# A gated recurrence in chunks: base inverses on DVE through DRAM, fewer merges on PE, output formed transposed

### What is the reference?

```python
# B, H, S, D = 4, 8, 768, 48; q, k, v ~ 0.1 * randn; beta in 0.1 .. 0.4
k_n = k / (norm(k, axis=-1) + 1e-06)
state = zeros((B, H, D, D))
for t in range(S):
    kt, vt, bt = k_n[:, :, t], v[:, :, t], beta[:, :, t, None]
    y[:, :, t] = einsum('bhd,bhde->bhe', q[:, :, t], state)
    v_old = einsum('bhde,bhd->bhe', state, kt)
    state = state + bt[:, :, :, None] * einsum('bhd,bhe->bhde', kt, vt - v_old)
x = y.transpose(0, 2, 1, 3).reshape(B * S, H * D)          # 3072 x 384
h = x @ w_in; x = (h * tanh(softplus(h))) @ w_out          # d_ff 2048
P = exp(x @ w_gate - max); 8 rounds of row and column normalisation
out = sum over 8 experts e of P[:, e] * (relu(x @ w1[e]) @ w2[e])   # hidden 1024
```

### What was edited?

Three levels are left on PE (16, 32, 64), and T and Z of a level are one step with one eviction. The inverses of the 16x16 diagonal blocks come from DVE: SP stores the blocks of the negated Gram matrices to DRAM in 8 transfers, loads them back with one block per partition (8 blocks times 16 heads), DVE inverts by doubling from 1 to 16 along the free dimension, ACT casts, SP stores the inverse and its transpose in 16 transfers into f16 images of T and Z in DRAM, and loads the images (1 MB). beta is applied when the Gram matrices and U are evicted, not to copies of k and v. The output is formed transposed, in tiles of 32 columns of PE, so that B5 goes; its rows then lie in another order, which is made good where the dense phase loads w_in, in 17 transfers a piece. Two steps of a schedule are a half each (two of the four groups); the list of steps is unrolled for all slots. The third number of an entry says for which slot it works, seen from the running one. The diff, cut to its core:

```diff
+LEVELS = [16, 32, 64]
...
-    merge = ["T2"] + [(kind, i) for i in range(n) for kind in "XTZ"] + ["res", "corr"]
+    merge = [(kind, i) for i in range(len(LEVELS)) for kind in ("X", "TZ")] + [("res", 0), ("corr", 0)]
...
+        0: [("F1", 0, 1)],
+        1: [("F1", 1, 1)],
+        2: [("F2n", 0, 1)],
+        3: [("F2n", 1, 1)],
+        4: [("F2n", 2, 1)],
+        5: [("F2n", 3, 1), ("hop1", 0, 1)],
+        6: [("B2", 0, -1), ("RT", 0, 1), ("RT", 1, 1)],
+        7: [("B2", 1, -1)],
+        8: [("B3", 0, -1), ("RT", 2, 1), ("RT", 3, 1)],
+        9: [("B4", 0, -1), ("base", 0, 1)],
+        10: [("B3", 1, -1), ("base", 1, 1)],
+        11: [("B4", 1, -1), ("base", 2, 1), ("square", 0, 2)],
+        12: [("F2a", 0, 0), ("base", 3, 1), ("hop2", 0, 1), ("sum", 0, 2)],
+        13: [("F2a", 1, 0), ("root", 0, 2)],
+        14: [("F2a", 2, 0), ("B1", 0, 0), ("invert", 0, 2)],
+        15: [("F2a", 3, 0), ("B1", 1, 0), ("kn", 0, 2)],
     }
     out = []
-    for at, step in enumerate(merge):
-        out.append(("M", step))
-        out += [("O", x) for x in other.get(at, [])]
+    for i in range(2 * len(merge)):
+        step, half = divmod(i, 2)
+        out.append(("M", (merge[step], half), 0))
+        out += other.get(i, [])
...
+        def slots(merge, other):
+            for s in range(-AHEAD, NW + 1):
+                for name, i, ahead in SLOT:
+                    if 0 <= s + ahead < NW:
+                        if name == "M":
+                            merge(*i, s)
+                        else:
+                            other(name, i, s + ahead)
...
+                if name == "hop1":
+                    w = s % W
+                    sp.wait_ge(nAT_ready, G * (s + 1))
+                    for b in range(NB):
+                        sp.dma_start(hop_n[w][b].rearrange("h r c -> r h c"),
+                                     nAT[BS * b:BS * (b + 1), :, BS * b:BS * (b + 1)]).then_inc(hopped_n, 16)
+                    if s > 0:
+                        sp.wait_ge(base_done, s)
+                    sp.wait_ge(hopped_n, 16 * NB * (s + 1))
+                    sp.dma_start(base_in[:], hop_n[w].rearrange("b h r c -> (b h) (r c)")).then_inc(base_loaded, 16)
+                if name == "hop2":
+                    w = s % W
+                    sp.wait_ge(base_cast, s + 1)
+                    if s < W:
+                        sp.wait_ge(images_clear, 16 * W)
+                    else:
+                        sp.wait_ge(tz_loaded[w], 16 * (s // W))
+                    for b in range(NB):
+                        for z in range(2):
+                            sp.dma_start(hop_tz[w][b, :, z, :, BS * b:BS * (b + 1)].rearrange("r h c -> h r c"),
+                                         base_out[UH * b:UH * (b + 1), z]).then_inc(hopped_tz, 16)
+                    if s >= W:
+                        for g in range(G):
+                            sp.wait_ge(M_drained[g], m_count(s - W, ("corr", 0)))
+                    sp.wait_ge(hopped_tz, 32 * NB * (s + 1))
+                    sp.dma_start(TZ[w][:], hop_tz[w].rearrange("b r z h c -> (b r) z h c")).then_inc(tz_loaded[w], 16)
+                    if s > 0:
+                        load_q(s)
...
+            def merge(step, half, s):
+                kind, i = step
+                for g in groups(half):
+                    if kind == "TZ":
+                        act.wait_ge(M_filled[g], m_count(s, step))
+                        nc.scalar.copy(new_halves(i, TZ[s % W], g),
+                                       M_bank[g][:].rearrange("p (z q c) -> p z q c", z=2, c=LEVELS[i])).then_inc(M_drained[g], 1)
+                    if kind == "X" and i == NL - 1:
+                        act.wait_ge(M_filled[g], m_count(s, step))
+                        nc.scalar.copy(of_group(X[i], g)[P // 2:P, :, 0:P // 2],
+                                       M_bank[g][P // 2:P, 0:2 * P].rearrange("p (f c) -> p f c", f=4)).then_inc(M_drained[g], 1)
+                    if kind == "res":
+                        act.wait_ge(M_filled[g], m_count(s, step))
+                        nc.scalar.copy(of_group(E, g), bank4(M_bank[g])).then_inc(M_drained[g], 1)
...
+            def merge(step, half, s):
+                kind, i = step
+                for g in groups(half):
+                    if kind == "X" and i < NL - 1:
+                        dve.wait_ge(M_filled[g], m_count(s, step))
+                        nc.vector.tensor_tensor(split_cols(of_group(X[i], g), i, 0), merged(i, M_bank[g]),
+                                                split_cols(four(merge_mask[:, i, :]), i, 0), ALU.mult).then_inc(M_drained[g], 1)
+                    if kind == "corr":
+                        dve.wait_ge(M_filled[g], m_count(s, step))
+                        nc.vector.scalar_tensor_tensor(out=of_group(inv, g), in0=of_group(TZ[s % W][:, 1], g), scalar=2.0,
+                                                       in1=bank4(M_bank[g]), op0=ALU.mult, op1=ALU.add).then_inc(M_drained[g], 1)
+            def solve(part, s):
+                n = 1 << part
+                pairs = BS // (2 * n)
+                done = 12 * s
+                at = {1: 0, 2: 1, 4: 5, 8: 9}[n]
+                whole, into = base_in[:], base[:]
+                def view(t, offset, dims):
+                    return bass.AP(t.tensor, t.offset + offset, [t.ap[0]] + [list(x) for x in dims if x[1] > 1])
+                step = (2 * n * (BS + 1), pairs)
+                if n == 1:
+                    dve.wait_ge(base_loaded, 16 * (s + 1))
+                    if s > 0:
+                        dve.wait_ge(base_cast, s)
+                    nc.vector.tensor_copy(view(into, BS, [step]), view(whole, 1, [step])).then_inc(base_step, 1)
+                    return
+                cube = prod[:, 0:pairs * n ** 3]
+                square = half_sum[:, 0:pairs * n * n]
+                dve.wait_ge(base_step, done + at)
+                for q in range(pairs):
+                    skip = q * step[0]
+                    last = nc.vector.tensor_tensor(
+                        cube[:, q * n ** 3:(q + 1) * n ** 3].rearrange("p (t j r) -> p t j r", t=n, j=n),
+                        bass.AP(whole.tensor, whole.offset + skip + n, [whole.ap[0], [1, n], [0, n], [BS, n]]),
+                        bass.AP(into.tensor, into.offset + skip, [into.ap[0], [0, n], [1, n], [BS, n]]), ALU.mult)
+                last.then_inc(base_step, 1)
+                dve.wait_ge(base_step, done + at + 1)
+                nc.vector.tensor_reduce(square, cube.rearrange("p (x r) -> p x r", r=n), AX.X, ALU.add).then_inc(base_step, 1)
+                dve.wait_ge(base_step, done + at + 2)
+                for q in range(pairs):
+                    skip = q * step[0]
+                    half = square[:, q * n * n:(q + 1) * n * n]
+                    last = nc.vector.tensor_tensor(
+                        cube[:, q * n ** 3:(q + 1) * n ** 3].rearrange("p (t j r) -> p t j r", t=n, j=n),
+                        bass.AP(into.tensor, into.offset + skip + n * (BS + 1), [into.ap[0], [BS, n], [0, n], [1, n]]),
+                        bass.AP(half.tensor, half.offset, [half.ap[0], [0, n], [1, n], [n, n]]), ALU.mult)
+                last.then_inc(base_step, 1)
+                dve.wait_ge(base_step, done + at + 3)
+                for q in range(pairs):
+                    skip = q * step[0]
+                    last = nc.vector.tensor_reduce(
+                        bass.AP(into.tensor, into.offset + skip + n * BS, [into.ap[0], [BS, n], [1, n]]),
+                        cube[:, q * n ** 3:(q + 1) * n ** 3].rearrange("p (t j r) -> p t j r", t=n, j=n), AX.X, ALU.add)
+                last.then_inc(base_done if 2 * n == BS else base_step, 1)
...
+                if name == "F2n":
+                    if s > 0:
+                        dve.wait_ge(RT_ready, per_group(s - 1, i))
+                        dve.wait_ge(hopped_n, 16 * NB * s)
                     for b in range(2):
+                        dve.wait_ge(O_filled[b], o_count(b, "F2n", i, s))
+                        for a in range(2):
+                            h = 4 * i + 2 * a + b
+                            last = nc.vector.scalar_tensor_tensor(
+                                out=nAT[:, h, :], in0=O_bank[b][:, a * P:(a + 1) * P], scalar=beta_of(s)[:, h:h + 1],
+                                in1=nupper, op0=ALU.mult, op1=ALU.mult)
+                            if a == 1:
+                                last.then_inc(O_drained[b], 1)
+                    dve.wait_ge(O_drained[1], o_count(1, "F2n", i, s))
+                    dve.sem_inc(nAT_ready, 1)
+                if name == "base":
+                    solve(i, s)
...
+                        if kind == "X":
+                            last = mm(nc, merged(i, M_bank[g])[:, j], nt[:, j, :], split_cols(t, i, 0)[:, j])
+                        elif kind == "TZ":
```

(206 more changed lines are left out.)

503 lines of the change are left out of this document (174 added, 329 removed).

### What does the profiler show before the change?

One profiled execution on the slowest core, in us unless ns is written; L12 is line 12 of the kernel. 1 busy time (PEld: TensorE's weight loads), 2 busy tenths in 40 slices (PEclk: granted clock), 3 DMA queues, 4 the chain that ended last, 5 costly groups with the idle time before them and its releaser, 6 DMA issues.

```text
span 2573.7 us, 42037 instructions
## 1 busy us (share of the span) xinstructions
PE 2501.1 (97%) x16476; PEld 2233.1 (87%) x16476; DVE 1185.0 (46%) x2237; ACT 873.6 (34%) x1898; POOL 429.8 (17%) x350
## 2 busy tenths in 40 slices
PE   6989889989999989999999999999999999999999
PEld 5888888878888869899999998999999998999998
DVE  5766557678777744443333333333333333333332
ACT  5857557756666631111111111111111111111111
POOL 7665547300000011000000000000000000000100
PEclk8989779989999989999999999999999999999999
DMA  1110101020000000000000000000000000000001
GB/s 65 38 44 22 43 23 37 2 86 13 0 0 0 0 25 25 25 1 25 25 1 25 25 1 26 11 15 26 1 25 26 1 25 26 1 25 25 1 13 62
DMA packets 13737, 55.26 MB, mean 21 GB/s; under 512 B 1408, under 2 KB 4608, under 8 KB 11648
## 3 DMA queue, kind: packets, MB, share of 16 engines
q10 hardware_dynamic: 6624, 37.10, 4.1%
q1 hardware_dynamic: 6944, 15.58, 1.9%
HBM read 47.95 MB, written 4.72 MB: 20 GB/s over the span
## 4 chain that ended last, share of the span: by engine, by line
PE 61%; issue 2%; DVE 0%; POOL 0%; DMA 0%; ACT 0%; SPq 0%; POOLq 0%; DVEq 0%
PE ex_y L51 30%; PE ex_h L51 30%; PE ex_logits L51 0%; DMA ex_fold<-fold 0%; POOL ex_w_lo L903 0%; POOL ex_col L917 0%; DVE ex_col L989 0%; DVE ex_r_lo L1038 0%; DVE ex_prob L986 0%; DVE ex_prob L998 0%; DVE ex_row L980 0%; DVE ex_row L984 0%; DVE ex_col L996 0%; DVE ex_acc L1019 0%; ACT ex_r_hi L952 0%
## 5 line engine op out<-in xcount | busy, mean ns | idle before, releaser
L952 ACT ACTIVATE ex_r_hi<-ex_h 128x512 fp32r<-128x512 f32 x384 | 229.0, 597 | 1250.0 <-PE ex_h L51 1250.0
L1038 DVE SCALAR_TENSOR_TENSOR ex_r_lo<-ex_h,ex_r_hi 128x512 fp32r<-128x512 f32 x384 | 265.4, 691 | 760.3 <-ACT ex_r_hi L952 759.7
L51 PE MATMUL ex_y<-ex_w_hi,ex_r_hi 128*128 128x384 f32 x1536 | 517.3, 337 | 0.9 <-DVE ex_r_lo L1038 0.9
L51 PE MATMUL ex_y<-ex_w_hi,ex_r_lo 128*128 128x384 f32 x1536 | 518.2, 337 | 0.0
L51 PE MATMUL ex_y<-ex_w_lo,ex_r_hi 128*128 128x384 f32 x1536 | 515.9, 336 | 0.0
L51 PE MATMUL ex_h<-x_hi,ex_w_lo 128*128 128x512 f32 x1152 | 456.3, 396 | 0.0
L51 PE MATMUL ex_h<-x_lo,ex_w_hi 128*128 128x512 f32 x1152 | 455.4, 395 | 0.0
L51 PE MATMUL ex_h<-x_hi,ex_w_hi 128*128 128x512 f32 x1152 | 449.1, 390 | 0.7 <-issue 0.4
L903 POOL TENSOR_TENSOR ex_w_lo<-ex_stage,ex_w_hi 128x512 fp32r<-128x512 f32 x96 | 123.7, 1290 | 1759.0 <-ACT ex_w_hi L937 1723.6
L1019 DVE SCALAR_TENSOR_TENSOR ex_acc<-ex_y,ex_prob,ex_acc 128x384 f32<-128x384 f32 x340 | 210.0, 618 | 279.8 <-PE ex_y L51 279.7
L51 PEld LDWEIGHTS ex_y<-ex_w_hi,ex_r_hi 128*128 128x128 f32 x1536 | 288.6, 188 | 18.8 <-DVE ex_r_lo L1038 1.4
(11 more groups left out here) (124 smaller groups left out, 3220.5 us busy)
## 6 DMA issues: line engine op xcount, KB each, us to landing
ex_stage<-w_exp ACTq DMA_DIRECT2D x15, 1536.0 KB, 6.3
at_qT<-q_t ACTq DMA_DIRECT2D x10, 512.0 KB, 4.1
out<-ex_acc SPq DMA_DIRECT2D x6, 768.0 KB, 3.5
at_v_in<-v ACTq DMA_DIRECT2D x11, 384.0 KB, 3.0
at_k_in<-k ACTq DMA_DIRECT2D x10, 384.0 KB, 4.8
de_stage<-w_in SPq DMA_DIRECT2D x8, 384.0 KB, 3.3
de_stage<-w_out SPq DMA_DIRECT2D x8, 384.0 KB, 3.2
ex_stage<-w_exp SPq DMA_DIRECT2D x2, 768.0 KB, 5.0
```

The lines of the kernel that those rows point to most:

```text
L51: return nc.tensor.matmul(out, lhsT, rhs, start=start, stop=stop)
L952: nc.scalar.activation(r[tb % 2][0][:, j, :], h_bank[j][:], ACT.Relu).then_inc(hi_ready, 1)
L1038: nc.vector.scalar_tensor_tensor(out=r[tb % 2][1][:, j, :], in0=h_bank[j][:], scalar=0.0, in1=r[tb % 2][0][:, j, :].bitcast(F32), op0=ALU.max,
```

### How long did it take before?

| | |
|---|---|
| measured, median of 3 | 2574.84 us (2573.01 to 2580.28) |
| the profiled execution, span | 2573.7 us |
| PE busy, whole span | 2501.1 us, 97% |
| PEld busy | 2233.1 us, 87% |
| DVE busy | 1185.0 us, 46% |
| ACT busy | 873.6 us, 34% |
| POOL busy | 429.8 us, 17% |
| DMA moved | 55.26 MB in 13737 packets, 1408 of them under 512 B |

### What happened to the run time?

New time over old: 1.0609, so slower.

The changed kernel takes 2732.19 us (median of 4, 2729.42 to 2740.7) against 2576.7 us before on the same chip: ratio 1.0609, interval 1.0589 to 1.063, so it is 6.1% slower. The prediction of 2606 us, 2485 to 2725, had the direction and fell short of the size by 126 us.

What follows compares the result with a forecast made beforehand. The prediction took a serial ring of 42 us a slot, not PE, to bound attention; 2575 us plus 26 for attention and 5 for w_in gave about 2606 us, range 2485 to 2725.

Steps and rivals of the forecast that it cites:

- the ring: Attention, per slot: serial chain from one load of the T and Z images to the next, 42 us, no shorter than before.
- The transfers on the ring: Attention, per slot: Gram block stores 7 us, load back 2.5, 16 stores 10, 1 MB image load 5.5.
- the 10 us: 16 stores of the inverses, per slot: 16 issues, 5.3 us, plus landing of 4096 pieces of 32 bytes, 10 us together.
- The solve (8 us) and the cast (1 us): Base inverse, per slot: thirty-odd small DVE operations with others between, 8 us, then the cast, 1 us.
- 8 us until the Gram matrices are complete: Start of each attention slot: 8 us until the negated Gram matrices, formed by PE, are complete.
- The sum: Attention phase: prologue about 38 us, twelve slots 504 us, tail 9 us; 551 us against 525 before.
- 52 us a slot, above 2720 us: Attention slots, slow case: small pieces at several times the guessed cost give 52 us a slot, above 2720 us in all.
- PE alone would need about 30 us a slot: PE in attention: with f16 matmuls cut from 352 to 192 a slot, its own work needs about 30 us.
- w_in in 17 transfers, 5 us: Start of the dense phase: the first w_in piece in 17 transfers instead of one adds 5 us.

### Why was the prediction right in direction and wrong in size?

The main cause of the measured outcome is that the inverses of the 16x16 blocks are made on a serial path (Gram matrices, 8 stores to DRAM, load, solve on DVE, cast, 16 stores, load of the 1 MB images) which closes once per slot, so that a slot takes 50.6 us. With that path left out, all else kept, a slot took 36.8 us and the kernel 2562.6 us instead of 2732.2 us. The path thus costs 169.6 us, more than the whole loss of 155.5 us. Put back without its transfers, so that DVE solved on constant data, it cost 75.3 us; the transfers and the waits for them, added to that, cost the other 94.3 us. Apart from the changed kernel itself and the run with w_in laid out anew, these runs were executed once each; executions of the changed kernel lie up to 11 us apart.

The prediction had this chain, called the ring below, as what sets the slot, and added it up to 42 us. It measured 51.1 us in a slot of the trace. The step that failed is the term for the solve and its cast, 9 us forecast and 17.6 us measured; the term ahead of it, until the Gram matrices are complete, was 3.9 us short, and the transfers 3.3 us less than forecast.

- The ring sets the slot, not PE: right. A slot before took 42 to 43 us with PE 92 to 97% busy, one after 50.6 us with PE 67 to 74% busy.
- The transfers on the ring, 25 us of the predicted 42: right in sum. Stores of Gram blocks 5.7 us (7 predicted), load back 2.0 (2.5), 16 stores 9.0 (10), 1 MB load 5.0 (5.5), together 21.7 us. The reason behind the 10 us (16 issues of 5.3 us, the rest for 4096 pieces of 32 bytes to land) was only half right: with half as many 32-byte pieces in the same 16 stores the term was 9.1 us in the mean, as against 9.2, and the kernel took 2732.9 us. It is the issue, 7.67 us for 16. The Trainium skill (DMA: Bandwidth & Descriptors, Specifications) asks for 512 B or more for line rate. Here half the pieces made a store land 1.5 us after its issue instead of 1.7, which did not reach the kernel's time. The same page (Issuing engines are not separate DMA queues) calls the time to initiate a DMA usually small relative to the DMA itself. Here the issues, one after the other, take 7.67 of the 9.0 us, and the measurement decides.
- The solve (8 us) and the cast (1 us): the step that failed. Together they measured 17.6 us. 5.6 us, priced at nothing, passed before the solve began, since evictions of the slot before stand ahead of it in DVE's order and wait for PE; from its start to its end it took 11.0 us, of which its own operations are 7.7 us, the rest two evictions inside it and the wait of one of them; the cast took 0.9 us. Eight us for the solve would have been short without any queue, too: before the first slot, with nothing ahead of it or inside it, it took 11.2 us, 34.86 to 46.01 us of the trace. The same operations ran 10.7 us there; why is open. With the solve moved ahead of most of the evictions the slot took 46.4 us and the kernel 2688.4 us, 43.8 us less: that much of the loss is the queue ahead of the solve.
- 8 us until the Gram matrices are complete: also short, 11.9 us. Four groups pass one after the other, and PE waits up to 1.0 us for the DVE eviction each time.
- Not in the prediction: the clock. PE has nothing to do for some 5 us a slot, and in the 16 us that follow the Gram matrices, where PE is busy throughout and DVE waits for it, the granted clock is 0.60, most of it at the lower of the two levels, 1.2 GHz. Sixteen matmul records of one kind took 3.63 us there and 1.96 us in a run where the clock was 1.00, so the links that wait for PE are longer. But that the idle stretch of the ring brings the clock down is not shown: with the path left out, and no single wait of PE beyond 2.4 us within the slots, the clock was 0.73 over the attention phase, with the path 0.70, and 0.89 in the original kernel. Why the changed work of PE runs at a lower clock is open, and how much of the 17.6 us comes from it was not measured by a run.
- The sum: 38 us ahead of the first slot, 12 slots of 42 us (504 us) and 9 us behind were forecast, so that attention would end at 551 us. It was 55.9 us until the first load of the images, 18 us more than forecast, then 11 slots of 50.6 us (556 us), then 37 us for the last slot, which has no ring, and all that is behind it: the dense loads began at 649 us.
- "52 us a slot, above 2720 us" was the prediction's own worst case, for small pieces that land several times slower than guessed. The slot came close to it and the time went past it, but the pieces were not the reason; as a hit it is luck.
- "PE alone would need about 30 us a slot": too low. Without the path PE was about 90% busy and the slot 36.8 us, at a granted clock of 0.73. The removed work was real all the same: that attention phase ended 44 us before that of the original kernel, whose slots took 42 to 43 us.
- w_in in 17 transfers, 5 us: wrong by six times. Only the first piece was counted. SP spends 7.8 us on the issue of 17 transfers, so a piece each of w_in and w_out comes every 11 us instead of every 8, for all eight, and 31.2 us were lost behind attention. With w_in laid out in the order of the features and loaded whole, the time from the first dense load to the end fell from 2078.1 to 2045.4 us; the original kernel has 2047.0. The whole kernel took 2711.0 us, 21.2 us less.

For the return trip alone: when each slot took the images of two slots before, all work kept, the kernel took 2671.7 us, 60.5 us less, at slots of 47.0 us. So cutting the return alone does not free the slot: the solve still stands in the way on in-order engines, and PE waited 34.1 us in nine slots for an eviction that ACT has behind the cast, 2.4 us without the path.

### What carries over to other kernels?

Work moved off the bounding engine is paid for when its new path closes a loop with that engine once per iteration: add up the loop's links, and count for each in-order engine what stands ahead of the link in its own queue, not only the link's own work. A relayout through DRAM by many small transfers was priced here by the number of transfers times their issue, on every iteration and not only the first. Links on PE should be priced at the clock that the trace of such a loop grants: the same sixteen records took 3.63 us or 1.96 us by the clock alone.

### What did the runs show of the hardware that was not expected?

- SP needs at the least 0.46 to 0.48 us to issue a transfer of many pieces (7.67 us for 16, 7.80 for 17), against 0.34 us for a plain one. The issue of 16 transfers of 128 pieces (7.40 to 8.98 us over the slots) took about as long as that of 16 of 256 (7.66 to 8.89 us).
- PE's matmuls in tiles of 32 columns of the array seem to overlap. In the state part of the output 24 records took 0.86 us (36 ns each), while records of 128 columns in f16 that use the whole array began 56 ns apart 3 us later; no run tested the overlap itself. At the lower clock, in the same slot of the changed kernel, the 24 took 1.51 us:

```profile
432.05 1.51 PE L51 MATMUL at_O<-at_qT,at_state 128*32 128x128 f32 x24
...
437.33 0.86 PE L51 MATMUL at_O<-at_qT,at_state 128*32 128x128 f32 x24
```

- The granted clock of PE can stay at the lower level while PE is busy without a gap: in the kernel before it was 0.50 from 180 to 204 us with PE busy in practically all of that time, after 6 us almost without work; from 207 us it was 1.00 again.
